# A mixture-of-experts kernel: first tile from the first chunk, two down-projection banks, last tile by halves

**Profiler page.** The page is one execution under the profiler, slowest core; times in us unless marked ns, Lnnn a source line. Parts: engine busy times, 40 slices in busy tenths (PEclk is TensorE's granted clock), DMA queues, the critical chain, the costliest instruction groups (busy, mean ns, idle before and its releaser), DMA issues.

```text
span 1189.9 us, 34833 instructions
## 1 busy us (share of the span) xinstructions
PE 1110.5 (93%) x11425; PEld 995.2 (84%) x11425; DVE 858.0 (72%) x1738; ACT 578.1 (49%) x1001; POOL 673.4 (57%) x494
## 2 busy tenths in 40 slices
PE   5665698999999999999999999999999999999995
PEld 2332398999999999999999999999999999999995
DVE  6889499696978969698896969879696643333331
ACT  6865443636455363544546454454644433333332
POOL 1036347386675857667585766848576573334343
PEclk9787699999999999999999999999999999999998
DMA  9997357455555555565564565454553575434422
GB/s 303 281 327 221 100 74 126 63 106 87 86 114 76 122 69 87 108 90 114 73 123 70 81 119 85 113 68 98 100 84 64 80 141 68 61 49 52 46 26 23
DMA packets 213451, 124.20 MB, mean 104 GB/s; under 512 B 144663, under 2 KB 205615, under 8 KB 211630
## 3 DMA queue, kind: packets, MB, share of 16 engines
q0 software_dynamic: 45024, 46.59, 27.8%
q1 hardware_dynamic: 168270, 75.39, 27.2%
HBM read 38.85 MB, written 59.63 MB: 83 GB/s over the span
## 4 chain that ended last, share of the span: by engine, by line
PE 84%; DVE 6%; ACT 4%; POOL 2%; issue 2%; DMA 1%; SPq 0%; DVEq 0%; ACTq 0%; PEldq 0%
PE psum L1087 13%; PE psum L1085 13%; PE psum L1088 13%; PE psum L1068 8%; PE psum L1072 8%; PE psum L1070 8%; PE psum L1071 8%; PE psum L1069 8%; DVE prod L643 2%; POOL sorted_rows L391 2%; PE psum L1006 1%; PE psum L1027 1%; ACT rows L477 1%; DVE late L808 1%; PE psum L1037 1%
## 5 line engine op out<-in xcount | busy, mean ns | idle before, releaser
L398 POOL DMA_INDIRECT out_rows<-late,xg x238 | 389.5, 1637 | 361.8 <-ACT late L514 233.9
L872 DVE SCALAR_TENSOR_TENSOR hidden<-psum,hidden 128x512 f16<-128x512 f32 x476 | 325.9, 687 | 268.6 <-ACT hidden L503 260.8
L503 ACT ACTIVATE hidden<-psum 128x512 f16<-128x512 f32 x476 | 284.0, 597 | 482.7 <-PE psum L1072 481.0
L1085 PE MATMUL psum<-w2s,hidden 128*128 x1904 | 468.4, 246 | 8.5 <-ACT late L514 8.5
L1087 PE MATMUL psum<-w2s,hidden 128*128 x1904 | 469.2, 246 | 0.0
L1088 PE MATMUL psum<-w2s,hidden 128*128 x1904 | 468.4, 246 | 0.0
L1068 PE MATMUL psum<-st,w1s 128*128 128x256 f16 x952 | 260.2, 273 | 5.3 <-issue 5.3
L1071 PE MATMUL psum<-st,w1s 128*128 128x256 f16 x952 | 260.2, 273 | 0.0
L1070 PE MATMUL psum<-st,w1s 128*128 128x256 f16 x952 | 260.2, 273 | 0.0
L1069 PE MATMUL psum<-st,w1s 128*128 128x256 f16 x952 | 260.2, 273 | 0.0
L1072 PE MATMUL psum<-st,w1s 128*128 128x256 f16 x952 | 260.2, 273 | 0.0
(11 more groups left out here) (169 smaller groups left out, 990.5 us busy)
## 6 DMA issues: line engine op xcount, KB each, us to landing
xb<-in_x SPq DMA_DIRECT2D x12, 1344.0 KB
out_rows<-zeros SPq DMA_DIRECT2D x19, 576.0 KB, 8.1
st<-sorted_rows SPq DMA_TRANSPOSE x357
st<-in_moe_w SPq DMA_DIRECT2D x5, 768.0 KB, 9.9
out_rows<-late,xg POOLq DMA_INDIRECT x238
wb<-in_weight_gen SPq DMA_DIRECT2D x14, 224.0 KB
w2s<-in_moe_w SPq DMA_DIRECT2D x3, 768.0 KB, 13.0
xg<-sorted_rows SPq DMA_DIRECT2D x119, 10.0 KB, 2.3
```

The costliest lines, as they stand in the source:

```text
L398: pool.indirect_dma_start(out=out, out_offset=bass.IndirectOffsetOnAxis(ap=xg[:, t % XB, s, E:E + 1].bitcast(I32), axis=0), in_=yo[t % NB] ...
L503: act.activation(hh[:, 2 * q:2 * q + 2, :].rearrange("p j t -> p (j t)"), psH[q][:, :], ACT.Relu).then_inc(hh_ready, 1)
L872: v.scalar_tensor_tensor(hl[:, hq, :].rearrange("p j t -> p (j t)"), psH[q][:, :], 0.0, hh[:, hq, :].rearrange("p j t -> p (j t)"), ALU.ma ...
L1085: nc.tensor.matmul(o, hh[:, j, hs], hi, start=(j == 0 and s == 0), stop=False, skip_group_check=True)
```

**Starting point.**

| | us |
|---|---|
| median of 3 runs | 1192.14 (1191.35 to 1192.32) |
| profiled execution | 1191.83 |
| its span | 1189.9 |
| PE busy | 1110.5 |
| DVE busy | 858.0 |
| POOL busy | 673.4 |
| ACT busy | 578.1 |

**Reference program.**

```python
w = exp(weight_gen - max); w = w / (sum(w) + 1e-9)            # [4, 3584, 8, 7]
x = einsum('bshk,bskhg->bshg', w, x_unf)                       # windows of 7 past positions
x = x.reshape(14336, 192)
noisy = x @ w_gate + log1p(exp(x @ w_noise)) * noise
top2 = the two largest of 8; top2_w = softmax over the two
for e in range(8):
    h = maximum(x[mask] @ w1[e], 0.0)                          # 192 -> 1024
    out[mask] += top2_w[mask, k, None] * (h @ w2[e])           # 1024 -> 192
```

**Change tried.** The diff does four things.

1. `sure(n)` gives tiles from chunk 0 alone: a new call `lay_out(1, 0, 1)` on DVE fixes tile 0 after chunk 0's counts (`counts(1)` on PE, new), in two parts around `low_rows(1)`. The next call is `lay_out(2, 1, 8)`. SP loads tile 0 after expert 7's weights, before `load_x(3)`; for that `xT[0]` has space of its own. Tiles 1 to 8 wait for chunk 1's scatters, as tile 0 did.
2. PE does `up(0, 0)` after the first two transposes of chunk 2 and `up(0, 1)` after the fourth; ACT does `x_squares(3)` after its first two ReLUs instead of before.
3. Down-projections use banks 4 and 5 in turn. At a tile's first pair PE waits for the copy of the tile before the last, not of the last.
4. In the last tile the two halves of 128 rows go to different banks (the second to bank 6, `psEnd`), the first half is finished ahead of three pairs of the second, and ACT copies it then.

```diff
 def sure(n):
-    return TPC * (n - ALONE + 2) + 1
+    return TPC * (n - 1) + 1 if n else 0
...
-        xT = [flat[:, i * held:(i + 1) * held].bitcast(F16).rearrange("p (b t) -> p b t", b=3) for flat, n in (
-            (st1[0][:, :, :].rearrange("p k f -> p (k f)"), 5), (st2s[:, :], 3)) for i in range(n)]
+        xT = [sb("xT", [P, 3, T], F16)] + [flat[:, i * held:(i + 1) * held].bitcast(F16).rearrange("p (b t) -> p b t", b=3) for flat, n in (
+            (st1[0][:, :, :].rearrange("p k f -> p (k f)"), 5), (st2s[:, :], 2)) for i in range(n)]
...
-        psY = bank[4]
+        psY, psEnd = bank[4:6], bank[6]
...
             load_expert(7)
+            sp.wait_ge(table_ready, 3)
+            sp.wait_ge(scattered[0], SENT)
+            load_rows(0)
             sp.wait_ge(taps_done, ALONE)
             load_x(ALONE)
...
-            for t in range(TILES):
+            for t in range(1, TILES):
...
-                for n in range(ALONE - 1, CHUNKS + 1):
-                    if t == (sure(n - 1) if n >= ALONE else 0):
-                        sp.wait_ge(table_ready, (n - ALONE + 2) * 3)
-                        for m in range(n - 1 if n >= ALONE else 0, min(n, CHUNKS)):
+                for n in range(2, CHUNKS + 1):
+                    if t == sure(n - 1):
+                        sp.wait_ge(table_ready, n * 3)
+                        for m in range(n - 1, min(n, CHUNKS)):
                             sp.wait_ge(scattered[m % 2], SENT * (m // 2 + 1))
...
                 for s in range(TH):
-                    act.activation(yo[buf][:, s, :], psY[:, s * D:(s + 1) * D], ACT.Copy,
+                    ends = s and t == TILES - 1
+                    if ends:
+                        act.wait_ge(y_done, t + 2)
+                    act.activation(yo[buf][:, s, :], psEnd[:, 0:D] if ends else psY[t % 2][:, s * D:(s + 1) * D], ACT.Copy,
                                    scale=gsel[buf][:, s:s + 1]).then_inc(yo_ready, 1)
...
-            x_squares(ALONE)
             high_hidden(0, 0)
             high_hidden(0, 1)
+            x_squares(ALONE)
...
             low_w1(4)
+            listing = lay_out(1, 0, sure(1))
+            next(listing)
             emit(low_rows(1))
+            emit(listing)
             next(norms[2])
...
-            emit(lay_out(ALONE - 1, 0, sure(ALONE - 1)))
+            emit(lay_out(2, sure(1), sure(2) - sure(1)))
...
-            def down(t, q, o2):
+            def down(t, q, o2, halves=range(TH)):
...
-                    for s in range(TH):
+                    for s in halves:
                         hs = slice(s * P, (s + 1) * P)
-                        o = psY[:, s * D:(s + 1) * D]
+                        first = s == 0 or t == TILES - 1
+                        o = psEnd[:, 0:D] if s and first else psY[t % 2][:, s * D:(s + 1) * D]
...
-                        nc.tensor.matmul(o, hh[:, j, hs], hi, start=(j == 0 and s == 0), stop=False,
+                        nc.tensor.matmul(o, hh[:, j, hs], hi, start=(j == 0 and first), stop=False,
...
+            def down_last(t, o2):
+
+                for q, s in ((1, 0), (2, 0), (0, 1), (3, 0), (1, 1), (2, 1), (3, 1)):
+                    down(t, q, o2, (s,))
...
             add_product(1, 6)
+            counts(1)
             transpose_group(1, 0, 2)
...
             transpose_group(2, 1, 2)
-            logits(2, 0, 2)
-            transpose_group(2, 2, 2)
-            logits(2, 1, 2)
-            transpose_group(2, 3, 2)
-            logits(2, 2, 2)
-            logits(2, 3, 2)
             pe.wait_ge(w1_low, E)
             pe.wait_ge(w2_low, E)
             pe.wait_ge(x_tile[0], 3 * 16)
             at = offsets(0)
             up(0, 0, at[0])
+            logits(2, 0, 2)
+            transpose_group(2, 2, 2)
+            logits(2, 1, 2)
+            transpose_group(2, 3, 2)
             up(0, 1, at[0])
+            logits(2, 2, 2)
+            logits(2, 3, 2)
...
-                    if q == 0 and t:
-
-                        pe.wait_ge(yo_ready, t * TH)
-                    down(t, q, o2)
+                    if q == 0 and t >= 2:
+
+                        pe.wait_ge(yo_ready, (t - 1) * TH)
+                    if t < TILES - 1:
+                        down(t, q, o2)
+                    elif q == 0:
+                        down(t, q, o2, (0,))
+                    elif q == 1:
+                        down_last(t, o2)
```

More of the change, by code:

```diff
@@ L53, in sure @@
 def sure(n):
-    return TPC * (n - ALONE + 2) + 1
-assert all(sure(n) <= filled(n) for n in range(ALONE - 1, CHUNKS))
+    return TPC * (n - 1) + 1 if n else 0
+assert all(sure(n) <= filled(n) for n in range(1, CHUNKS))
 LAST = TILES - sure(CHUNKS - 1)
@@ L209, in build @@
         psCnt = psM[:, 448:448 + E]
-        psW = psY[:, 0:2 * E]
+        psW = psY[0][:, 0:2 * E]
         (w_loaded, taps_done, taps_set, prod_ready, prod_used, noise_loaded, gate_w_loaded,
@@ L279, in zero_out, with load_rows @@
                                  zeros[:, :].unsqueeze(1).broadcast_to([P, ZERO_ROWS, D])).then_inc(out_zeroed, 16)
+            def load_rows(t):
+                if t >= XB:
+                    sp.wait_ge(tile_added, t - XB + 1)
+                r = sp.value_load(rowt[0:1, t:t + 1], min_val=0, max_val=E * RPE)
+                for b in range(3):
+                    sp.dma_start(xT[t % XB][:, b, :], xs[bass.ds(r, T), b * P // 2:(b + 1) * P // 2].bitcast(F16),
+                                 transpose=True).then_inc(x_tile[t % XB], 16)
+                sp.dma_start(xg[:, t % XB, :, :], xs[bass.ds(r, T), D:].rearrange("(s p) w -> p s w", p=P)
+                             ).then_inc(rows_loaded[t % XB], 16)
             out_p = out.rearrange("(p r) d -> p r d", p=P)
@@ L673, in lay_out @@
             def lay_out(n, at, tiles, final=False):
-                dve.wait_ge(counts_done, n - ALONE + 2)
+                dve.wait_ge(counts_done, n)
                 if final:
```

**Effect.** Change in run time: -1.0%.

The changed kernel took 1177.86 us (median of three runs: 1177.40, 1177.86, 1181.86) against 1192.14 before: a ratio of 0.9895 [0.9875, 0.9915], 14.3 us less. The forecast was 1185.8 with a range of 1182.5 to 1189.2: the direction was right, the gain was more than twice the 6.2 us of the sum. The profiled execution took 1177.40, its span 1175.6.

What follows compares the result with a forecast made beforehand. PE, busy 93% of the span, paces the tiles. The terms 3.2 - 1.7 + 3.9 + 0.8 = 6.2 us, off the profiled 1191.83, give 1185.6; forecast 1185.8 as the runs' median is 0.3 higher, range 1182.5 to 1189.2.

Steps and rivals of the forecast that it cites:

- the start: Up to the first row transposes: VectorE's group work begins 2.9 us earlier, plus 0.3 of pauses; 3.2 us gained (2.3 to 3.8).
- the fall of the clock: At the first row transposes: PE's wait grows to 3.6 us and the clock drops to half, costing 1.7 us.
- the groups: Ten groups with two down-projection banks: bank waits go, part is given back at the row transposes; 3.9 us gained (0 to 8.5).
- the halves: Last tile: first half done 1.5 us before the end, so GpSimd's second add starts earlier; 0.8 us gained (0 to 1.5).
- The offset's read: Before tile 0's first up-projection: about 1.1 us after the first transposes' 1.3, so it starts near 136.3.
- The clock: Tile 0's first up-projections: half clock for 5.1 us, ten matmuls of 0.21, then logits and transposes taking 1.9 more.
- The added table: VectorE after `low_rows(1)`: 15 operations of tile 0's table paid whole, moving chunk 1's positions and scatter 2.6 us later (2.3 to 2.7).
- rival B: The forecast without the clock's fall at the first transposes: 1184.1 us; chance 0.27.
- A: The forecast itself, with the clock's fall at the first row transposes: 1185.8 us; chance 0.40.
- Rival C: The row split is no barrier: VectorE's list moves with PE, all ten bank waits are won, 8.5 us: 1181.2; chance 0.05.
- Tile 1: PE reaches it at 146.1 to 147.2 instead of 151.26; its scatter and load would allow 145.0.
- Rival G: PE's clock falls for 3.3 us in each of ten groups, costing 17 us: 1202.8, slower; chance 0.05.

Runs made afterwards that it cites:

- e2: The changed kernel with one down-projection bank again and the last tile whole, so only tile 0 early: 1185.91 us, ratio 0.9947 to the kernel before.
- e7: The changed kernel with `x_squares(3)` on ScalarE right after `high_rows(2)`, ahead of tile 0's first ReLUs: 1179.15 us, ratio 0.9906 to the kernel before.
- e9: The changed kernel with `x_squares(3)` put back ahead of tile 0's first ReLU, as in the kernel before: 1183.26 us, ratio 0.9927 to the kernel before.
- e1: The kernel before with only the two down-projection banks: 1186.12 us, ratio 0.9951 to the kernel before.
- e3: The kernel before with only the last tile by halves: 1191.98 us, ratio 1.0000 to the kernel before.
- e10: The kernel before plus tile 0's added table and `counts(1)`, tile 0 loaded and computed as before: 1193.62 us, ratio 1.0013 to the kernel before.
- e11: The kernel before with only the row transposes and logits one slot later, one bank: 1188.76 us, ratio 0.9976 to the kernel before.
- e6: The kernel before with two down-projection banks and the row transposes one slot later: 1176.67 us, ratio 0.9885 to the kernel before.
- e5: The changed kernel with a group's row transposes and logits one slot later: 1171.42 us, ratio 0.9834 to the kernel before.
- e4: The changed kernel unaltered, run four more times: 1178.58 us, ratio 0.9888 to the kernel before.

**Why the prediction was off.**

The profiled executions differ by 14.4 us where the sum had 6.2. Of the 8.2 between them 3.3 are the start (6.5 instead of 3.2), 1.7 the fall of the clock that didn't come, 2.3 the groups and the last stretch (6.2 instead of 3.9) and 1.4 the scatter of the prologue; the halves take 0.5 back. No single term carries the miss.

**The start, forecast 3.2, and the largest miss.** From chunk 2's split to the first row transposes the kernel after took 8.7 us less, of which the table takes 2.2 back: 6.5 net. A part of that belongs to the banks (the first group's wait, see below); without them (e2) it is 5.7, and timed the start gave 6.2. The step that failed is the time of VectorE's operation for the third pair: forecast 145.6 to 146.7, measured 141.99. That is 7.0 earlier than before instead of 2.9, read from the start of the span. Read from chunk 2's split it is at 17.77 before and 9.92 after, and less the table's 2.2 it is 5.6 earlier. The forecast was 146.1 in the middle, 4.1 later than measured. Four terms of it:

- *The offset's read.* I put 1.1 us for it after the first transposes' 1.3 and had `up(0, 0)` 2.4 behind their start. It came 1.2 behind (132.13 to 133.34), with no pause between the transposes and it. So the 1.1, which are the time from the load's landing to the first matmul in the kernel before (141.27 to 142.37), did not come on top: 1.2 us.
- *The clock.* I took the 5.1 us of half clock of the earlier trace rows to start with tile 0. They were the end of a longer stretch, as this row of the kernel before shows, and not set off by the 5.33 us in front of tile 0:

```profile
131.00:142.30 11.30, 4.25 (x48) 3.46 (x48) 1.35 (x4) 6.31 (x9) 1.92 (x2) 0.50 0.19 47
```

In the kernel after, where PE had tile 0's work to do, the half-clock stretch was 3.4 us and had ended at 135.6, when PE had done the first up-projection and little more. The logits and transposes up to `up(0, 1)` took 1.05 (135.47 to 136.52) where I had 1.9, and `up(0, 1)` 1.1 where I had 1.1 to 2.1. By the middle values that is 1.3 us.

- *The added table.* 2.3, the lower bound, for the 2.6 that I took: 0.3.
- *The part before it.* 1.4 us are the scatter of the stretch up to chunk 1's split, no gain of the change. The four make 1.2 + 1.3 + 0.3 + 1.4 = 4.2 for the 4.1.

What VectorE gained was kept, as I had argued: from the third pair's operation to the first transposes it took 57.37 us before and 56.53 after, so 0.8 came from its pauses, where I had 0.3. But the third pair's operation alone does not fix the first transposes: in e7 it came 2.1 earlier and they came 0.8 earlier, in e9 it came within 0.2 of its place and they came 2.8 later. That it was the bound in the change itself is argued from the chain, not shown.

**The clock's fall, forecast -1.7.** In the kernel after it didn't come: PE's wait was 3.25 (forecast 3.6) and the clock stayed at 1.00. In e1, e7 and e9 it came after a wait of the same length, for 3.4 us in the first two and twice as long in e9, and cost 1.4, 1.3 and 2.8. From tile 1 on it came in no trace after the waits of 1.6 or less, and it came after the 2.6 in e9. So rival B holds for the kernel after, and the mechanism of A for its neighbours. The size was 0.3 too high for e1 and e7, the condition (the length of the pause) was not enough to tell. One of the three runs of the changed kernel took 1181.86 at a mean clock of 0.975, against 0.977 in the other two; whether the fall is a part of that isn't known, as there is no trace of that run.

**The groups, forecast 3.9.** The mechanism was right. The bank waits went; ten waits at the transposes came instead, of 0.27 to 0.49 idle each (forecast 0.2 to 0.4), 4.7 us in all by the pitch of the matmuls, so that of ten times 0.85 there were 3.8 kept. Of the two groups with less slack one gave more back (0.65 by pitch, the others 0.43 to 0.51) and the other, the last of the ten, did not; in e1 both did (0.81 and 0.79, the others 0.44 to 0.48). But the ten groups together gained 5.3, and the stretch behind them, which has no bank wait, 0.9. The difference is a cost that the profile doesn't call a wait. The first matmuls of the down-projection of a tile's first pair, in a timeline of PE in the kernel before, with one bank:

```profile
1164.16 0.25 PE L1085 MATMUL psum<-w2s,hidden 128*128 x1
1164.26 0.25 PE L1087 MATMUL psum<-w2s,hidden 128*128 x1
```

The same in the kernel after, with two:

```profile
265.41 0.25 PE L1095 MATMUL psum<-w2s,hidden 128*128 x1
265.49 0.25 PE L1097 MATMUL psum<-w2s,hidden 128*128 x1
```

With one bank the second matmul follows 0.10 after the first, with two 0.08; the 12 matmuls of that pair take 0.94 and 0.91, and all other pairs 0.91 in both kernels. In the traces of all five kernels with one bank (before, e2, e3, e10, e11) the second matmul follows after 0.107 to 0.111 on the mean, in the nine traces with two after 0.083. 0.03 us in each of 112 tiles is 3.4 us. In the 32 tiles of the last stretch it should be 1.0, and there are 0.9 (e1: 1.2). In the 80 tiles of the ten groups it should be 2.4, of which only 5.3 - 3.8 = 1.5 are seen; that the barrier gives the rest back is argued. Where the barrier is away nearly all is there: from e11 to e6 the ten groups take 10.2 us less, for ten times 0.85 and these 2.4 together 10.9. Rival C, no barrier, fell with the ten waits and with e5 and e6, which moved the barrier and got what C had promised.
The Trainium skill, TensorE: Matmul & The Clock Gate, section "HAM oscillation", has double-buffering PSUM bring no further gain in its kernel. Here it brought 6.0 us (e1): the measurement decides.

**The table and tile 0's neighbours.** Tile 1 was forecast for 146 to 147 and began at 143.12, where the chain through chunk 1's scatter allowed it (the wait of 0.73 at L1077); my bound for that, 145.0, was 1.9 too late, 1.4 + 0.3 of it by the two terms above. Tile 1's load was thus closer to being the bound than I said, and e7 showed it becomes the bound once VectorE's list starts 2 us earlier.

**The halves, forecast 0.8 (0 to 1.5).** From PE's last matmul to the end it is 0.35 us less in the trace after and 0.4 less in e3's, and e3's 12 runs show nothing (0.9992 to 1.0009). The open point was what holds GpSimd's first add. The trace of e3 answers it:

```profile
1174.33 1.56 POOL L398 DMA_INDIRECT out_rows<-late,xg  x1 [0.31 <-issue]
...
1176.74 0.42 ACT L517 ACTIVATE late<-psum,gsel 128x192 f32<-128x192 f32 x1 [1.61 <-PE psum L1092]
...
1178.59 1.55 POOL L398 DMA_INDIRECT out_rows<-late,xg  x1 [2.71 <-DMA out_rows<-late,xg]
```

The copy is ready at 1177.16, but the add waits until 1178.59 for the landing of the previous tile's adds, where it stood in the earlier trace rows too (1178.54). It starts 4.26 us after the previous tile's second add; in the kernel before it was 4.37, though there the copy was ready only about when the add began. The 0.35 and 0.4 are no gain at the end either: in the kernels with halves PE's last matmul starts 3.54 to 3.63 us after that same add, in those without 3.31 to 3.39, and from the add to the end it is 15.5 to 15.75 us in both. The step that failed is that the second add could move while the first stays.

**Rival G, slower by the clock,** fell: 1.00 from 200 to 1163. The Trainium skill, same page, "A second HAM failure mode: psum-queue depth-cycling", has a clock that oscillates with the cycling of banks; with two and four banks in turn no trace here shows it: from tile 1 on every fall of the clock stands behind a wait of PE of 2.6 us or more.

**To carry to other kernels.**

Before counting a removed wait as won, find the next place where the same engine meets another one's list, and read its slack: here it gave back over half of each wait, and moving that meeting point by one slot (2 us) brought 6 to 8 us on top of the second bank, against 3 without it. In a start-up phase, work forward to the operation that opens the long list of the bounding engine. Don't add up pauses and delays that were measured on an empty queue when the new order has queued work to run in them: they are what was too dear in the forecast here. Read also the moment at which the clock fell, and not only the pause in front of the slow stretch. Small work placed ahead of the first item that feeds PE (the squares in e9) cost a wait of nearly its own length (2.6 of 2.9 us) and a fall of the clock.

**What was not expected of the hardware.**

- The clock fell at a wait of PE of 3.2 us in e1, e7 and e9 and not at one of 3.2 to 3.25 in the kernel after and in e4. All five are in the same place, between the same operations, and what tells them apart is open. The fall lasted 3.4 us in e1 and e7 and 6.8 in e9, and the group after it took 1.4, 1.3 and 2.8 us longer.
- The first pair of down-projections of a tile is 0.03 us shorter when it goes to another bank than the tile before's, though no wait shows in either case. It is there in all kernels with one bank and in none with two; its cause wasn't tried.
- The read of tile 0's offset cost PE nothing visible behind queued transposes (tile 0's first matmul at 133.34, the modelled end of those at 132.13 + 1.42), where I had put the 1.1 us from landing to matmul of the kernel before.
- The same prologue took 84.5 to 89.1 us in the traces, which is more than most of the effects told of here; only differences within a stage could be read from single traces.
